# Queries and keys transposed by VectorE in 32x32 blocks instead of by TensorE, and scores as two 64x64 array tiles

## The diff under test

From the second batch on, `load_qk` fetches q and k in pieces of 32 positions' 32 values (128 bytes each), eight loads a pair instead of four, so that `turn_qk` on VectorE yields `qT` or `kT` whole by one transpose in 32x32 blocks of 128 x 576. The transposes on TensorE and the copies out of PSUM are left out there (the first batch keeps them). `qT` loses its zeros: scores are two matmuls a block, head 0 on rows 0 to 63 into partitions 0 to 63, head 1 on rows 64 to 127 into partitions 64 to 127. A dilated block now has 64 rows a head instead of 48 (16 of them unused), in all four batches: the masks, the exponentials, the normalisation and the transposes of the probabilities work on 128 rows instead of 96.

```diff
@@ load_qk
-            if b > 0:
-                sp.wait_ge(tr_done, b * TR + 4 * (i - 1))
...
-                    sp.dma_start(t[:, :, h * DH:(h + 1) * DH], src[bass.ds(b, 1), 2 * c + h].rearrange(
-                        "o (p j) d -> p (o j) d", j=JT)).then_inc(qk_loaded[s], 16)
+                if n == 0 and b == 1 and i < 2:
+                    sp.wait_ge(tr_done, TR + 4 * (i - 1))
+                elif n == 0:
+                    sp.wait_ge(qk_turned, turned_pairs(b, i - 2))
+                for h in range(2):
+                    for e in range(2):
+                        g = 2 * h + e
+                        sp.dma_start(raw[s][n][UNIT * g:UNIT * (g + 1), :].rearrange("x (w e) -> x w e", e=UNIT),
+                                     src[bass.ds(b, 1), 2 * c + h].rearrange("o (w i) d -> i (o w) d", i=UNIT)[
+                                         :, :, UNIT * e:UNIT * (e + 1)]).then_inc(qk_loaded[s], 16)
@@ pe_scores
-                last = pe.matmul(scores_bank(b, G)[0:M, m * nk:(m + 1) * nk], qT[s][:, blk * M:(blk + 1) * M],
-                                 kT[s][:, k0:k0 + nk], start=True, stop=True)
+                q0 = blk * QUERIES[dil]
+                for h in range(2):
+                    rows = slice(h * DH, (h + 1) * DH)
+                    last = pe.matmul(scores_bank(b, G)[h * QROW:(h + 1) * QROW, m * nk:(m + 1) * nk],
+                                     qT[s][rows, q0:q0 + QROW], kT[s][rows, k0:k0 + nk], start=True, stop=True)
@@ pe_steady: all sixteen pe_use(...) are gone; act_steady: all ten move_use_a(...) are gone
@@ new on VectorE
+        def turn_qk(dve, b, i, n):
+            s = i % 2
+            if n == 0:
+                dve.wait_ge(qk_loaded[s], 64 + 128 * ((b - 1) * 2 + i // 2 + 1))
+                dve.wait_ge(s_done, b * GA + ENDS[i - 2] if i >= 2 else (b - 1) * GA + ENDS[i + 2])
+            to = (qT, kT)[n][s][:, 0:S]
+            if PAIRS[i][0]:
+                nc.vector.transpose(to.rearrange("x (r u) -> x u r", r=DILATION),
+                                    raw[s][n].rearrange("x (u r) -> x u r", r=DILATION)).then_inc(qk_turned, 1)
             else:
+                nc.vector.transpose(to, raw[s][n]).then_inc(qk_turned, 1)
@@ dve_steady (the twelve move_use_d are gone)
+            turn_qk(dve, a, 0, 0)
+            turn_qk(dve, a, 0, 1)
             move_proj(dve_copy, dve, m, 4)
             dve_mask2(dve, m, 0, 0)
+            turn_qk(dve, a, 1, 0)
             dve_mask2(dve, m, 0, 1)
             dve_mask(dve, a, 0)
             move_proj(dve_copy, dve, m, 6)
             dve_mask(dve, a, 1)
+            turn_qk(dve, a, 1, 1)
             dve_norm(dve, a, 0)
             dve_mask(dve, a, 2)
             dve_mask2(dve, m, 1, 0)
+            turn_qk(dve, a, 2, 0)
...
+            turn_qk(dve, a, 2, 1)
...
+            turn_qk(dve, a, 3, 0)
...
+            turn_qk(dve, a, 3, 1)
@@ move_probs
-            nk, n = KEYS[dil], NB * ROWS[dil]
-            nc.scalar.copy(pt[G % 2][0:nk, 0:n], PA[0:nk, 0:n]).then_inc(pt_moved, 1)
+            nk, nq = KEYS[dil], QUERIES[dil]
+            to, turned_p = (t[0:nk, 0:NB * ROWS].rearrange("x (m z) -> x m z", z=QROW)[:, :, 0:nq] for t in (pt[G % 2], PA))
+            nc.scalar.copy(to, turned_p).then_inc(pt_moved, 1)
@@ start of VectorE
             for t in qT:
-                dve.memset(t[:, :], 0.0).then_inc(q_zeroed, 1)
+                dve.memset(t[:, S:S + QROW - QD], 0.0).then_inc(q_zeroed, 1)
```

More of the change, by code:

```diff
@@ L35 @@
 SEQ = S // DILATION
+QROW = 64
 QCOLS = 2 * S
@@ L116, in build @@
         raw_all = sb("raw_all", [P, 4 * JT * 2 * DH])
-        raw = [[raw_all[0:QROWS, (2 * s + n) * JT * 2 * DH:(2 * s + n + 1) * JT * 2 * DH].rearrange(
-            "x (j c) -> x j c", j=JT) for n in range(2)] for s in range(2)]
+        raw = [[raw_all[:, (2 * s + n) * JT * 2 * DH:(2 * s + n) * JT * 2 * DH + S] for n in range(2)] for s in range(2)]
         raw_h = [[raw_all[0:QROWS, (2 * s + n) * JT * 2 * DH:(2 * s + n + 1) * JT * 2 * DH].rearrange(
@@ L274, in build @@
         q_zeroed = sem("q_zeroed")
+        qk_turned = sem("qk_turned")
         wor_t = sem("wor_t")
@@ L318, in build @@
         BLK = {False: plain_blocks(), True: dilated_blocks()}
-        ROWS = {False: 2 * QP, True: 2 * QD}
+        ROWS = 2 * QROW
+        QUERIES = {False: QP, True: QD}
         KEYS = {False: KP, True: KD}
@@ L336, in build, with moved_uses, turned_pairs @@
         USE_A = [1, 2, 2, 3]
-        def moved_uses(b, n):
+        def moved_uses(n):
             i, j = divmod(n, 4)
-            return b * 12 + 3 * i + USE_D[j], b * 12 + 3 * i + USE_A[j]
+            return 3 * i + USE_D[j], 3 * i + USE_A[j]
+        def turned_pairs(b, i):
+            return 2 * ((b - 1) * len(PAIRS) + i + 1)
         def moved_x(n, par):
@@ L349, in load_qk @@
             c, s = PAIRS[i][1], i % 2
-            if b > 0:
-                sp.wait_ge(tr_done, b * TR + 4 * (i - 1))
             for n, src in enumerate((q, k)):
-                t = raw[s][n]
-                for h in range(2):
-                    if b == 0:
+                if b == 0:
+                    for h in range(2):
                         to = raw_h[s][n] if i < 2 else raw_first[s][n]
@@ L520, in _ @@
             pool.sem_inc(ident_ready, 1)
-            for band, nq, nk in ((band_p, QP, KP), (band_d, QD, KD)):
+            for band, nk in ((band_p, KP), (band_d, KD)):
                 fill(band[:, :, :], 0.0)
                 for j, more, shift in ((slice(0, 1), 1, 0), (slice(1, band.shape[1]), band.shape[1] - 1, WINDOW)):
-                    select(band[0:nq, j, :], [[0, more], [-1, nk]], shift, 1, ALU.is_ge, NEG)
-                    select(band[0:nq, j, :], [[0, more], [1, nk]], WINDOW - 1 - shift, -1, ALU.is_ge, NEG)
-                if nq == QP:
+                    select(band[0:QROW, j, :], [[0, more], [-1, nk]], shift, 1, ALU.is_ge, NEG)
+                    select(band[0:QROW, j, :], [[0, more], [1, nk]], WINDOW - 1 - shift, -1, ALU.is_ge, NEG)
+                if nk == KP:
                     pool.sem_inc(band_top, 1)
-            pool.dma_start(band_d[QD:2 * QD], band_d[0:QD]).then_inc(band_copied, 16)
+            pool.dma_start(band_d[QROW:2 * QROW], band_d[0:QROW]).then_inc(band_copied, 16)
             pool.wait_ge(band_copied, 16)
@@ L686, in keys, with x_free @@
             return min(S, T0[t] + P)
[L688 to L693, removed]
+        def x_free(pe, m, ys, late=0):
             if m is not None:
@@ L701, in x_free, with use_bank, pe_use @@
                     pe.wait_ge(proj_moved[0], m * NPROJ_B[0] + 5 + late // 2)
-        def use_bank(a, n):
-            return S2[1] if a == 0 and n % 2 == 1 else X
+        def use_bank(n):
+            return S2[1] if n % 2 == 1 else X
         def scores_bank(b, G):
             return S2[0] if b == 0 and G % 2 == 1 else SA
-        def pe_use(pe, m, a, n, ys, late=0):
-            if a is None:
-                return
+        def pe_use(pe, n):
             i, j = divmod(n, 4)
             s = i % 2
[L714 to L726, removed]
+            to = use_bank(n)
+            if n >= 2:
+                d, c = moved_uses(n - 2)
+                pe.wait_ge(use_moved_d, d)
+                pe.wait_ge(use_moved_a, c)
+            if j == 0:
+                pe.wait_ge((qk_loaded if i < 2 else qk_first_loaded)[s], 64)
             src_h = (raw_h if i < 2 else raw_first)[s][j // 2]
             for c in range(4):
[L729 to L736, removed]
+                for h in range(2):
+                    last = pe.matmul(to[h * DH:(h + 1) * DH, c * QROWS:(c + 1) * QROWS],
+                                     src_h[:, h, 4 * (j % 2) + c, :], ident[0:QROWS, 0:QROWS],
+                                     start=True, stop=True)
             last.then_inc(tr_done, 1)
@@ L749, in pe_scores @@
             s = i % 2
-            M, nk = ROWS[dil], KEYS[dil]
-            if g == 0:
-                d, c = moved_uses(b, 4 * i + 3)
+            M, nk = ROWS, KEYS[dil]
+            if g == 0 and b == 0:
+                d, c = moved_uses(4 * i + 3)
                 pe.wait_ge(use_moved_d, d)
@@ L755, in pe_scores @@
                 pe.wait_ge(q_zeroed, 2)
+            elif g == 0:
+                pe.wait_ge(qk_turned, turned_pairs(b, i))
             if b == 0:
@@ L798, in pe_values @@
             pe.wait_ge(pt_moved, b * GA + G + 1)
-            nq = M // 2
+            nq = QUERIES[dil]
             for m, (blk, k0) in enumerate(blks):
@@ L986, in pe_first @@
         def pe_first(pe, a):
-            pe_use(pe, None, a, 0, 0)
-            pe_use(pe, None, a, 1, 0)
+            pe_use(pe, 0)
+            pe_use(pe, 1)
             pe_band(pe)
-            pe_use(pe, None, a, 2, 0)
-            pe_use(pe, None, a, 3, 0)
+            pe_use(pe, 2)
+            pe_use(pe, 3)
             turn_over(pe, O2, 1)
-            pe_use(pe, None, a, 4, 0)
+            pe_use(pe, 4)
             pe_scores(pe, a, 0)
```

(119 more changed lines are left out.)

90 lines of the change are left out of this document (17 added, 73 removed).

## What the kernel has to compute

```python
# q, k, v: (4 batches, 8 heads, 576 positions, 64)
scores = scale * np.matmul(q, k.transpose(0, 1, 3, 2))
rel = pos[:, None] - pos[None, :]
mask_plain = (rel >= 0) & (rel < 32)
mask_dil = (rel >= 0) & (rel < 32 * 4) & (rel % 4 == 0)
masks = np.stack([mask_plain if h < 4 else mask_dil for h in range(8)], axis=0)
scores = np.where(masks[None], scores, -1e9)
attn = np.exp(scores - np.max(scores, axis=-1, keepdims=True))
attn = attn / (np.sum(attn, axis=-1, keepdims=True) + 1e-09)
x = np.matmul(attn, v)
...
```

## Where the time went without the edit

| what | value |
|---|---|
| time, median of 3 runs | 661.77 us (661.14 to 664.55) |
| the profiled execution | 663.13 us, span 661.3 us |
| TensorE (PE) busy over the span | 648.2 us, 98% |
| VectorE (DVE) busy over the span | 403.5 us, 61% |
| ScalarE (ACT) busy over the span | 395.9 us, 60% |
| chain that ended last | PE 94%, DVE 3%, issue 1% |
| 70 to 105 us, of 35 us | PE 35.00, DVE 31.80, ACT 28.75 busy |
| queue of SyncE's loads | 79136 packets, 44.73 MB, 24.5% of 16 engines |
| granted TensorE clock | 0.996 of full speed |

### Profiler output for the unedited kernel

One profiled execution on the slowest core, in us unless ns is written; L12 is line 12 of the kernel. 1 busy time (PEld: TensorE's weight loads), 2 busy tenths in 40 slices (PEclk: granted clock), 3 DMA queues, 4 the chain that ended last, 5 costly groups with the idle time before them and its releaser, 6 DMA issues.

```text
span 661.3 us, 23265 instructions
## 1 busy us (share of the span) xinstructions
PE 648.2 (98%) x8569; PEld 479.1 (72%) x8569; DVE 403.5 (61%) x1051; ACT 395.9 (60%) x938; POOL 217.4 (33%) x225
## 2 busy tenths in 40 slices
PE   9999999999999999999999989999999999999996
PEld 7888777787777877776564657777777777777774
DVE  4854898258882598724557765555555555555553
ACT  4853688346873478713551356666766667666672
POOL 4510001000010000100003546757656556566663
PEclk9999999999999999999998999999999999999999
DMA  8795126511274210600105218361351781111110
GB/s 173 169 222 122 38 63 183 141 45 40 54 205 119 57 38 6 188 20 0 41 33 214 91 30 284 102 232 48 121 197 40 284 285 48 36 40 29 36 44 23
DMA packets 87527, 68.46 MB, mean 104 GB/s; under 512 B 70184, under 2 KB 70716, under 8 KB 87472
## 3 DMA queue, kind: packets, MB, share of 16 engines
q1 hardware_dynamic: 79136, 44.73, 24.5%
q0 software_dynamic: 8336, 23.01, 10.4%
HBM read 196.63 MB, written 10.35 MB: 313 GB/s over the span
## 4 chain that ended last, share of the span: by engine, by line
PE 94%; DVE 3%; issue 1%; POOL 0%; SPq 0%; DVEq 0%; ACT 0%; POOLq 0%; DMA 0%
PE bank L1351 20%; PE bank L1383 20%; PE bank L843 10%; PE bank L839 6%; PE bank L764 5%; PE bank L938 5%; PE bank L922 4%; PE bank L804 4%; PE bank L893 4%; PE bank L864 3%; PE bank L777 3%; PE bank L735 2%; PE bank L742 2%; PE bank L731 2%; PE bank L869 1%; PE bank L957 1%
## 5 line engine op out<-in xcount | busy, mean ns | idle before, releaser
L642 POOL DMA_INDIRECT qT<-mixture_rows,idx x86 | 132.8, 1544 | 54.3 <-issue 22.4
L1351 PE MATMUL bank<-raw_all,qT 128*32 128x256 f32 x2560 | 146.5, 379 | 0.5 <-DVE qT L2463 0.5
L1383 PE MATMUL bank<-stage_b,kT 128*32 128x256 f32 x2496 | 142.9, 379 | 1.5 <-DVE kT L2467 1.5
L1351 PEld LDWEIGHTS bank<-raw_all,qT 128*32 128x32 f32 x2560 | 99.4, 110 | 39.5 <-DVE qT L2463 1.0
L1383 PEld LDWEIGHTS bank<-stage_b,kT 128*32 128x32 f32 x2496 | 97.7, 110 | 38.6 <-DVE sm L2471 1.9
L1537 ACT COPY stage_b<-w_all 128x2048 f32 x39 | 74.1, 1900 | 33.5 <-PE bank L1383 33.5
L1537 ACT COPY raw_all<-w_sb 128x2048 f32 x40 | 76.0, 1900 | 6.8 <-DVE tab_i L2355 1.8
L1888 DVE COPY raw_all<-w_sb 128x2048 f32 x40 | 49.3, 1233 | 45.9 <-ACT qT L1834 45.1
L1888 DVE COPY stage_b<-w_all 128x2048 f32 x39 | 47.8, 1226 | 44.5 <-PE bank L1383 43.9
L655 POOL DMA_INDIRECT out_dram<-sm,idx_out x43 | 49.7, 1156 | 63.5 <-DVE sm L2471 45.2
L843 PE MATMUL bank<-stage_b,w_all 128*128 128x288 f32 x256 | 68.5, 413 | 0.0
(11 more groups left out here) (240 smaller groups left out, 989.9 us busy)
## 6 DMA issues: line engine op xcount, KB each, us to landing
w_sb<-in_moe_w_dram SPq DMA_DIRECT2D x38, 2048.0 KB
w_all<-in_moe_w_dram SPq DMA_DIRECT2D x38, 2048.0 KB
w_sb<-in_moe_w_dram POOLq DMA_DIRECT2D x12, 512.0 KB, 4.8
w_all<-in_moe_w_dram POOLq DMA_DIRECT2D x12, 512.0 KB, 4.9
mixture_rows<-y_sb SPq DMA_DIRECT2D x16, 256.0 KB, 2.4
raw_all<-in_q_dram SPq DMA_DIRECT2D x28, 144.0 KB
raw_all<-in_k_dram SPq DMA_DIRECT2D x28, 144.0 KB
v_dil<-in_v_dram SPq DMA_DIRECT2D x42, 80.0 KB, 3.4
```

The source lines that it names most:

```text
L642: pool.indirect_dma_start(out=x_all[:, s % XBUF, u * P:(u + 1) * P], out_offset=None, in_=pieces_of_rows, in_offset=bass.IndirectOffsetOnA ...
L1351: last = pe.matmul(h[u][j * UNIT:(j + 1) * UNIT, 0:F // PIECES_X].rearrange("x (b l) -> x b l", b=NF), x[:, (u * NC + c) * UNIT:(u * NC + ...
L1383: last = pe.matmul(y[j * UNIT:(j + 1) * UNIT, 0:DW], x[:, (u * NF + n) * UNIT:(u * NF + n + 1) * UNIT], w[:, n, h * DW:(h + 1) * DW], star ...
```

## Expected

TensorE was taken as the bound in the three batches running both attentions, with VectorE close behind. Transposes removed less wider probabilities gave 9.4 us, loads and VectorE's order returned 3: 661.8 - 9.4 + 3 = 655.4 us, range 648 to 667.

## Timing with the edit

Run time went down by 0.69%.

The changed kernel takes 658.51 us (median of 7 runs, 655.86 to 658.94) against 661.85 us (median of 7, 661.14 to 664.55). The ratio is 0.9931, 95% interval 0.9917 to 0.9946: about 4.5 us or 0.7% faster. (The two medians are 3.3 us apart, the two means 4.5.) The profiled executions are 7.3 us apart, 663.13 and 655.86 us, and not all of that belongs to the change. 1.5 us lie in the last batch of attention, 84.80 against 83.27 us: the kernel before has a stretch there, from 348.25 to 351.67 us, in which the granted TensorE clock is 0.50 (1.2 instead of 2.4 GHz), 0.83 over the 10 us around it, and the changed one has none. 0.8 us lie ahead of the part in which both attentions run; the traces of runs that share the changed kernel's first part reach this point anywhere from 44.8 to 46.3 us. The last stage is equal, 290.65 and 290.56 us.

What follows compares the result with a forecast made beforehand.

Steps and rivals of the forecast that it cites:

- The transposes removed: Mixed batches, TensorE: 48 groups of four transposes at 0.25 us each leave the path, 12.0 us off.
- The scores in 64x64 tiles: TensorE scores groups, 0.49 us each: two 64x64 tiles side by side cost the same as 128-row matmuls, no change.
- The wider dilated probabilities: TensorE transposes of dilated probabilities: 128 rows instead of 96, 0.33 us a group against 0.25; 32 groups add 2.6 us.
- VectorE's load: VectorE, each batch: 12 copies of about 0.45 us traded for 8 block transposes of 0.8 us, about even, 6.4 us.
- The 3 us given back: Second batch: slower-issued loads in twice the packets make VectorE wait, and its order is tighter; 3 us allowed.
- The strongest way to slower: Twelve pairs' loads each issued 3.3 us later, 40 us; half stops VectorE, then TensorE: 672 us; slower had 0.17.

## Review

### Why the prediction was right, and which terms were not

The prediction was 655.4 us with 648 to 667 as its range; the kernel takes 658.5 us, 0.7% faster than before. The direction and the mechanism held: TensorE was the bound in the three batches that run both attentions ("the mixed batches" below), and taking its transposes of q and k off it shortened them, by 4.6 us of 240. The gain is 4.5 us instead of 6.4, and that it came out so near is in part luck: two wrong terms on TensorE nearly cancelled.

The main cause of the gain: 48 groups of TensorE transposes left a path that TensorE sets. They held it for 14.8 us in the mixed batches. What that time is worth can be told from a run of the changed kernel in which as many transposes were put back as idle work: it took 1.5% longer (ratio 1.008 instead of 0.9931 to the kernel before), and the mixed batches 9.0 us more.

- The transposes removed, put at 12.0 us from one group of 0.25 us: 14.8 us, 0.31 us a group. The one place that was read was among the shortest; they range from 0.25 to 0.40 us.
- The scores in 64x64 tiles, taken to cost the same as one matmul over all 128 rows: this is the term that failed most. With the tiles and the wider dilated blocks alone, on top of the kernel before, the kernel took 668.0 against 661.6 us, ratio 1.011, and the mixed batches 5.5 us more. The two tiles do run side by side, and the scores take as long as before. But the group ahead of each of the 42 scores groups holds TensorE 0.096 us longer, 4.0 us in all, since the weights of a tile aren't loaded under the last matmuls of the full array.
- The wider dilated probabilities, put at 2.6 us over four batches, which is 2.0 in the mixed ones: they add about 1.7 us there, 0.25 of that at places counted in the 4.0. This term was about right.
- So on TensorE the prediction took off 12.0 - 2.6 = 9.4 us; the traces show 14.8 - 4.7 = 10.1. The tiles' half of the change is a loss. It is the other half, the transposes moved to VectorE and the copies that went with them, that gains: from 1.011 to 0.9931, 1.8%, and 10.1 us of the mixed batches (245.49 to 235.38).
- VectorE's load, called "about even" at 6.4 us a batch: twelve copies of 0.45 us are 5.4 us, so by the prediction's own figures VectorE got 1 us a batch more. The eight turns take 7.6 us, since the dilated ones are 1.15 us each and not 0.8, and VectorE is busy 4.7 us more over the mixed batches. The total was not far off, and the places were what mattered: with all turns cut to 32 columns the mixed batches were 4.2 us shorter, in three waits of TensorE a batch. With only the strided writing of the dilated ones taken away, they were 2.2 us shorter.
- The 3 us given back, argued from loads in twice the packets and from VectorE's tighter order: the second reason holds and costs more than 3 us, the first does not. Nothing in the changed kernel waits for these loads, and a pair's eight take 4.4 us to issue (55.91 to 60.29), not 6.7. In the kernel before, with only its loads cut into 128-byte pieces, they did cost time, 665.4 against 661.6 us. In that run TensorE stood idle 1.2 us for one of them, and right behind that its granted clock fell to 0.50 for 3.4 us, which cost another 1.5 us. In the changed kernel the nearest pair is turned 3.5 us after its last load was issued.

The account of the mixed batches: transposes off TensorE -14.8; tiles and wider blocks +4.7 (the 5.5 without the 0.9 by which the transposes themselves grew, as these are gone); VectorE's turns ahead of what TensorE waits for +4.2. These three are measured, each against a different kernel. The sum of -5.9 leaves 1.3 us to the measured -4.6. Nearly all of it lies in groups that had stood ahead of a removed transposes group: between the run with the tiles alone and the one with the turns cut short, the projections grew by 0.8 us and the second attention's probabilities by 1.0, and its scores fell by 0.4. Three new waits of 0.2 us for ScalarE are among them; the cause of the rest is open. That the time removed from TensorE isn't all gained, since part of it had covered waits, is shown by the idle transposes: of their 16.1 us only 9.0 lengthened the batches.

The strongest way to slower, that half of the later issue of the loads stops VectorE and TensorE, did not happen. The loss that the prediction put at nothing lay in the tiles.

### What to carry to other kernels

Work moved off the bound engine is worth its time less the waits that it had covered: here 14.8 us of it went, and 9 to 10 us were the value. What the replacement costs is decided by where it stands in the other engine's order, and not by how busy that engine is: a long instruction ahead of a result that the bound engine wants costs its length less the slack at that place. Here 0.95 us less of a transpose gave 0.6 us back, and 0.38 us less gave 0.35. Array tiles should be priced with the group ahead of them and with both ends of their own group: here, where small tiled groups alternate with full-array ones, each change of tiles cost 0.096 us ahead of the group and a plain group, from its start to the next group's, saved 0.05. And a sum read off one place of the timeline should be checked against the other places of the same group. A slower run should be checked for its granted clock before all of its loss is put down to a wait.

### What the runs showed of the hardware

- Ahead of a group of 64x64 tiles the group on the full array held TensorE 0.096 us longer (42 places, 4.0 us), and the same was seen ahead of 128x64 tiles (0.25 to 0.34 us). The weight loads of the tiled group begin with its first matmul at all 42 places, where untiled ones began 0.06 to 0.24 us before it at 39 of 42.
- Two 64x64 fp32 tiles with 96 moving columns a head do run at once: their matmuls start 7 ns apart, pairs follow every 83 ns where full matmuls of 96 columns followed every 112, and with slower ends of the group the plain scores took 11.6 us instead of 12.5.
- A VectorE transpose in 32x32 blocks of 128x576 fp32 took 0.77 us written straight and 1.15 us written with a stride of 144 elements.
- Loads of 576 pieces of 128 bytes took 0.53 us each to issue into 32 partitions and 0.83 us into 72.
- In the run with the loads cut, the granted clock was 1.0, TensorE stood idle for 1.23 us (until 67.46 us), and from 68.16 to 71.57 us the clock was 0.50, though TensorE was busy for all of 68.20 to 71.50. A projection of 16 matmuls took 3.46 us in it, 1.97 us at the full clock. The kernel before had a stretch as long, from 348.25 us, without a wait like that ahead of it.
